# SoLU's first two tiles begin inside attention, and attention's row sums come from a column of ones

**Profiler page.** One profiled execution on the slowest core, in us unless ns is written; L12 is line 12 of the kernel. 1 busy time (PEld: TensorE's weight loads), 2 busy tenths in 40 slices (PEclk: granted clock), 3 DMA queues, 4 the chain that ended last, 5 costly groups with the idle time before them and its releaser, 6 DMA issues. The chain is left out here.

```text
span 724.3 us, 12862 instructions
## 1 busy us (share of the span) xinstructions
PE 639.8 (88%) x4596; PEld 575.3 (79%) x4596; DVE 443.0 (61%) x784; ACT 404.5 (56%) x767; POOL 293.3 (40%) x277
## 2 busy tenths in 40 slices
PE   2899999999999999689999998834998999999993
PEld 1798989898999999468888887724887989888883
DVE  5479898988889897074664654362653336555620
ACT  3388888888888898155446455112553335445520
POOL 3247676767776874652430100003133030431221
PEclk9999999999999999799999999965999999999998
DMA  4745455545555330521210000008566255665310
GB/s 122 211 110 138 112 152 138 152 121 144 132 154 143 89 88 3 184 108 59 73 44 29 14 15 30 14 15 305 165 230 211 88 175 179 231 216 199 118 34 13
DMA packets 37380, 86.11 MB, mean 119 GB/s; under 512 B 6719, under 2 KB 8895, under 8 KB 37314
## 3 DMA queue, kind: packets, MB, share of 16 engines
q1 hardware_dynamic: 33474, 75.78, 35.6%
q0 software_dynamic: 3840, 9.45, 3.9%
HBM read 53.74 MB, written 12.58 MB: 92 GB/s over the span
## 5 line engine op out<-in xcount | busy, mean ns | idle before, releaser
L448 DVE TENSOR_TENSOR p_lo<-t_ps,p_hi 128x384 f16<-128x384 f32 x192 | 104.0, 548 | 17.3 <-ACT p_hi L328 17.2
L328 ACT ACTIVATE p_hi<-t_ps 128x384 f16<-128x384 f32 x192 | 91.4, 488 | 40.6 <-PE t_ps L558 40.1
L443 DVE TENSOR_REDUCE neg_max<-s_ps 128x1 f32<-128x768 f32 x96 | 91.6, 954 | 20.0 <-PE s_ps L547 19.2
L558 PE MATMUL t_ps<-consts,p_exp 128*128 128x128 f32 x576 | 94.5, 280 | 8.8 <-DVE p_lo L448 7.7
L547 PE MATMUL s_ps<-KK,QQ 128*128 128x384 f32 x384 | 93.4, 366 | 0.0
L570 PE MATMUL pv_ps<-v_cut,p_hi 128*128 128x192 bf16 x576 | 90.0, 246 | 0.7 <-ACT pv_sb L328 0.5
L1242 POOL DMA_INDIRECT out<-x_t,info x24 | 24.3, 1011 | 161.8 <-ACT x_t L1251 125.5
L352 ACT ACTIVATE p_exp<-s_ps,neg_max 128x768 f32<-128x768 f32 x96 | 86.6, 902 | 1.7 <-DVE neg_max L443 1.7
L571 PE MATMUL pv_ps<-v_cut,p_lo 128*128 128x128 bf16 x576 | 87.4, 219 | 0.0
L558 PEld LDWEIGHTS t_ps<-consts,p_exp 128*128 128x128 f32 x576 | 70.7, 146 | 18.6 <-issue 11.8
L547 PEld LDWEIGHTS s_ps<-KK,QQ 128*128 128x128 f32 x384 | 64.7, 195 | 0.2 <-issue 0.2
(11 more groups left out here) (216 smaller groups left out, 1713.9 us busy)
## 6 DMA issues: line engine op xcount, KB each, us to landing
w_raw<-in_w SPq DMA_DIRECT2D x40, 512.0 KB, 3.9
x_t<-in_w SPq DMA_DIRECT2D x24, 512.0 KB, 3.6
QQ<-qk_hi SPq DMA_DIRECT2D x32, 192.0 KB, 3.2
KK<-qk_hi SPq DMA_DIRECT2D x32, 192.0 KB, 3.7
qk<-in_qT SPq DMA_DIRECT2D x16, 192.0 KB, 3.9
qk<-in_kT SPq DMA_DIRECT2D x16, 192.0 KB, 4.3
QQ<-qk_lo SPq DMA_DIRECT2D x16, 192.0 KB, 4.0
KK<-qk_lo SPq DMA_DIRECT2D x16, 192.0 KB, 4.0
```

The costliest lines, as they stand in the source:

```text
L328: return nc.scalar.activation(out, in_, ACT.Copy, **kw)
L443: V.tensor_reduce(neg_max[:, g % PB:g % PB + 1], both(s_ps[g % 2]), AX.XY, ALU.max, negate=True).then_inc(max_done, 1)
L448: V.tensor_tensor(p_lo[g % PB][:, TH * i:TH * (i + 1), :], t_ps[i][:, 0:HALF].rearrange("p (k q) -> p k q", q=P), p_hi[g % PB][:, TH * i:T ...
L558: ins = nc.tensor.transpose(t_ps[i][:, P * k:P * (k + 1)], p_exp[g % PX][:, P * kt:P * (kt + 1)], ident)
```

**Starting point.**

| what | before |
|---|---|
| median of 3 runs | 724.65 us (724.56 to 728.5) |
| profiled execution, its own time / span | 726.12 us / 724.3 us |
| PE busy | 639.8 us (88%) |
| DVE busy | 443.0 us (61%) |
| ACT busy | 404.5 us (56%) |
| POOL busy | 293.3 us (40%) |
| mean granted TensorE clock | 0.963 |

**Task.**

```python
def _attn_ref(q, k, v, centroids):             # 2 batches, 8 heads, 768 tokens, head_dim 64
    q_n, k_n, c_n = (t / (norm(t) + 1e-06) for t in (q, k, centroids))
    q_assign = argmax(q_n @ c_n.T); k_assign = argmax(k_n @ c_n.T)     # 16 clusters
    scores = where(q_assign == k_assign, q @ k.T / sqrt(D), -1e9)
    attn = exp(scores - max(scores))
    attn = attn / (sum(attn) + 1e-09)
    return attn @ v

def _moe_ref(x, w_in, w_out, g_ln):            # x: 1536 x 512, d_ff 1024
    h = x @ w_in
    e = exp(h - max(h)); sm = e / (sum(e) + 1e-09)
    solu = h * sm
    ln = (solu - mean(solu)) / sqrt(var(solu) + 1e-06) * g_ln
    return ln @ w_out

# then _moe2_ref: gate, top-1 of 8 experts, w1, relu, w2, weighted by the gate
# out = _moe2_ref(_moe_ref(rows of _attn_ref), ...)
```

**Modification.** SoLU's PSUM tensors, x buffers, small tiles and semaphores move into a class made before attention, and attention uses the same PSUM banks. Tile 0's up is issued on TensorE before attention's last tile, tile 1's up after it; tile 0's maximum, exp, normalise, square root and transposes and tile 1's maximum run at the end of attention's block. The last head does the transposes of the pair before it at its tiles 0 and 1 instead of 3 and 4. V's cut parts get one more column, of ones, so that PV gives the row sums; the exp has no accumulator any more, and the sums (an upper and a lower part, and 1e-9 in a fixed third column) are added by a reduction one head's step later. The expert stage takes the same x buffers, in a new layout.

```diff
+class SoluStart:
+    STEPS = 11
+    def __init__(self, nc, sb, psum, sem, x_t, win, xs, ident):
...
+        self.h_ps = [psum(f"h_ps{s}", [P, self.NB, 512]) for s in range(2)]
+        self.lnt_ps = psum("lnt_ps", [P, 2, 512])
+        self.one_ps = [psum(f"one_ps{s}", [P, 512]) for s in range(2)]
...
# methods cut_x_high, cut_x_low, exps, square_root, top, normalise, up, turn_ln:
# SoLU's own functions of before, moved here with the same instructions and waits
# attention
+        VW = 3 * D + 1
-        v_cut = [sb(f"v_cut{s}", [P, T, 3 * D], BF16) for s in range(2)]
+        v_cut = [sb(f"v_cut{s}", [P, T, VW], BF16) for s in range(2)]
-        pv_sb = [sb(f"pv_sb{s}", [P, T, 3 * D], F32) for s in range(2)]
+        pv_sb = [sb(f"pv_sb{s}", [P, T, VW + 1], F32) for s in range(2)]
-        s_ps = [psum(f"s_ps{i}", [P, 2, 512]) for i in range(2)]
-        t_ps = [psum(f"t_ps{i}", [P, 512]) for i in range(2)]
-        pv_ps = psum("pv_ps", [P, 512])
-        misc = psum("misc", [P, 512])
+        s_ps = start.h_ps
+        t_ps = [start.lnt_ps[:, i, :] for i in range(2)]
+        pv_ps, misc = start.one_ps
+        first_e, first_z = (dense_raw[r][:, :].rearrange("p (b n) -> p b n", n=512) for r in range(2))
+        first_ln = dense_raw[0][:, :].rearrange("p (c t) -> p c t", t=P)
# pair_of
+            first = 0 if h == HEADS - 1 else TH
+            if h >= 3 and h % 2 == 1 and first <= t < first + 2:
+                return (h - 3) // 2, t - first
# gpsimd, at the end
+            for i in range(2):
+                start.cut_x_low(pool, i, i)
             normalise(HEADS - 1)
+            start.cut_x_low(pool, 2, 0)
# scalar: exps(g)
-                if t == 0 and h >= 2:
-                    act.wait_ge(inverse, 2 * (h - 1))
                 nc.scalar.activation(as_banks(p_exp[g % PX][:, :]), both(s_ps[g % 2]), ACT.Exp,
-                                     bias=neg_max[:, g % PB:g % PB + 1],
-                                     accum_out=denom[h % 2][:, t:t + 1]).then_inc(exp_done, 1)
+                                     bias=neg_max[:, g % PB:g % PB + 1]).then_inc(exp_done, 1)
# scalar: the loop and its end
+                    if g == G - 3:
+                        for i in range(2):
+                            start.cut_x_high(act, i, i)
+            act.wait_ge(dense_step, dense_steps(PIECES))
+            start.exps(act, 0, 0, first_e)
             for i in range(2):
                 x_out(HEADS // 2 - 1, i)
+            start.cut_x_high(act, 2, 0)
+            start.square_root(act, 0)
# vector
-                dve.wait_ge(exp_done, T * (h + 1))
+                dve.wait_ge(pv_out, T * (h + 1))
-                V.tensor_scalar(denom[s][:, :], denom[s][:, :], 1e-9, None, ALU.add).then_inc(inverse, 1)
+                V.tensor_reduce(denom[s][:, :], pv_sb[s][:, :, 3 * D:VW + 1], AX.X, ALU.add).then_inc(inverse, 1)
+                V.memset(v_cut[s][:, :, 3 * D:VW], 1.0)
+                V.memset(pv_sb[s][:, :, VW:VW + 1], 1e-9)
-                    if t == T - 1:
-                        invert(h)
+                    if t == LAG and h >= 1:
+                        invert(h - 1)
+            start.top(dve, 0, 0)
+            invert(HEADS - 1)
+            dve.wait_ge(dense_step, dense_steps(PIECES))
+            start.normalise(dve, 0, 0, first_e, first_z, first_ln)
+            start.top(dve, 1, 1)
# tensor
-                    mm(pv_ps[:, 0:3 * D], p_hi[g % PB][:, kt, :], vc[:, kt, :], start=kt == 0, stop=False)
-                    ins = mm(pv_ps[:, D:3 * D], p_lo[g % PB][:, kt, :], vc[:, kt, D:3 * D], start=False,
+                    mm(pv_ps[:, 0:VW], p_hi[g % PB][:, kt, :], vc[:, kt, :], start=kt == 0, stop=False)
+                    ins = mm(pv_ps[:, D:VW], p_lo[g % PB][:, kt, :], vc[:, kt, D:VW], start=False,
+                if g == G - 2:
+                    pe.wait_ge(exp_done, G - 1)
+                    start.up(pe, 0, 0)
+            pe.wait_ge(exp_done, G)
+            start.up(pe, 1, 1)
             for i in range(2):
                 turn_x(HEADS // 2 - 1, i)
+            pe.wait_ge(lo_done, 2 * G)
+            start.turn_ln(pe, 0, first_ln)
# solu_block: cuts, up(0), up(1), top(0), top(1), exps(0), normalise(0), root(0), turn_ln(0) left out;
# the rest calls start's methods
-            pe.wait_ge(gate_in, 16)
+                if below(i, 1):
+                    pe.wait_ge(gate_in, 16)
# experts
-        xs = [sb(f"ex_{p}", [P, KC, PAIR], F32R) for p in ("hi", "lo")]
+        # xs comes in as [P, 2, KC, P]; the pair is xs[p][:, :, c, :]
```

More of the change, by code:

```diff
@@ L28, in const_layout, with cut_x_high, cut_x_low, exps @@
     return out, at
-def attention(nc, a, x_t, win, wout, consts, const_at):
+class SoluStart:
+    STEPS = 11
+    def __init__(self, nc, sb, psum, sem, x_t, win, xs, ident):
+        self.nc, self.win, self.xs, self.ident = nc, win, xs, ident
+        self.KC, self.FF = win[0].shape[1], win[0].shape[2]
+        self.FC, self.NB = self.FF // P, self.FF // 512
+        self.x_tiles = x_t[:, :, :].rearrange("p (c b) s -> p c (b s)", c=self.KC)
+        self.NT = self.x_tiles.shape[2] // P
+        self.neg_top = sb("neg_top", [P, 1], F32)
+        self.den = sb("den", [P, 2], F32)
+        self.stats = sb("stats", [P, self.NB, 6], F32)
+        self.mv = sb("mv", [P, 2], F32)
+        self.root = sb("root", [P, 5], F32)
+        self.hold = sb("s_hold", [P, 1], F32)
+        self.h_ps = [psum(f"h_ps{s}", [P, self.NB, 512]) for s in range(2)]
+        self.lnt_ps = psum("lnt_ps", [P, 2, 512])
+        self.one_ps = [psum(f"one_ps{s}", [P, 512]) for s in range(2)]
+        self.xs_hi_done, self.xs_lo_done = sem("xs_hi_done"), sem("xs_lo_done")
+        self.h_full, self.top_done, self.e_done = sem("h_full"), sem("top_done"), sem("e_done")
+        self.step, self.root_done, self.lnt_full = sem("ln_step"), sem("root_done"), sem("lnt_full")
+    def cut_x_high(self, act, i, s):
+        if not (isinstance(i, int) and i < 2):
+            act.wait_ge(self.h_full, i - 1)
+        self.nc.scalar.activation(self.xs[0][:, s, :, :], self.x_tiles[:, :, bass.ts(i, P)],
+                                  ACT.Copy).then_inc(self.xs_hi_done, 1)
+    def cut_x_low(self, pool, i, s):
+        pool.wait_ge(self.xs_hi_done, i + 1)
+        self.nc.gpsimd.tensor_tensor(self.xs[1][:, s, :, :], self.x_tiles[:, :, bass.ts(i, P)],
+                                     self.xs[0][:, s, :, :], ALU.subtract).then_inc(self.xs_lo_done, 1)
+    def exps(self, act, i, s, e_sb):
+        act.wait_ge(self.top_done, i + 1)
+        if not (isinstance(i, int) and i == 0):
+            act.wait_ge(self.step, self.STEPS * (i - 1) + 3)
+        self.nc.scalar.activation(e_sb, self.h_ps[s][:, :, :], ACT.Exp, bias=self.neg_top[:, 0:1],
+                                  accum_out=self.den[:, 0:1]).then_inc(self.e_done, 1)
+    def square_root(self, act, i):
+        act.wait_ge(self.step, self.STEPS * i + 6)
+        self.nc.scalar.activation(self.root[:, 1:2], self.root[:, 0:1], ACT.Sqrt).then_inc(self.root_done, 1)
+    def top(self, dve, i, s):
+        dve.wait_ge(self.h_full, i + 1)
+        self.nc.vector.tensor_reduce(self.neg_top[:, :], self.h_ps[s][:, :, :], AX.XY, ALU.max,
+                                     negate=True).then_inc(self.top_done, 1)
+    def normalise(self, dve, i, s, e_sb, z, ln):
+        V, den, stats, mv, root, step = self.nc.vector, self.den, self.stats, self.mv, self.root, self.step
+        k = [self.STEPS * i]
+        def chain(ins):
+            ins.then_inc(step, 1)
+            k[0] = k[0] + 1
+            dve.wait_ge(step, k[0])
+        dve.wait_ge(self.e_done, i + 1)
+        chain(V.tensor_scalar(den[:, 1:2], den[:, 0:1], 1e-9, None, ALU.add))
+        chain(V.reciprocal(den[:, 1:2], den[:, 1:2]))
+        chain(V.scalar_tensor_tensor(z, e_sb, den[:, 1:2], self.h_ps[s][:, :, :], ALU.mult, ALU.mult))
+        for b in range(self.NB - 1):
+            V.bn_stats(stats[:, b, :], z[:, b, :])
+        chain(V.bn_stats(stats[:, self.NB - 1, :], z[:, self.NB - 1, :]))
+        V.memset(self.hold[:, :], 0.0)
+        chain(V.bn_aggr(mv[:, :], stats[:, :, :]))
+        chain(V.tensor_scalar(root[:, 0:1], mv[:, 1:2], 1e-6, None, ALU.add))
+        dve.wait_ge(self.root_done, i + 1)
+        chain(V.reciprocal(root[:, 2:3], root[:, 1:2]))
+        chain(V.scalar_tensor_tensor(root[:, 3:4], root[:, 0:1], root[:, 2:3], root[:, 1:2], ALU.mult, ALU.add))
+        chain(V.tensor_scalar(root[:, 3:4], root[:, 3:4], 0.5, None, ALU.mult))
+        chain(V.reciprocal(root[:, 4:5], root[:, 3:4]))
+        if not (isinstance(i, int) and i == 0):
+            dve.wait_ge(self.lnt_full, i)
+        chain(V.tensor_scalar(ln, z.rearrange("p b (c t) -> p (b c) t", t=P), mv[:, 0:1], root[:, 4:5],
+                              ALU.subtract, ALU.mult))
+    def up(self, pe, i, s):
+        pe.wait_ge(self.xs_hi_done, i + 1)
+        if not (isinstance(i, int) and i < 2):
```

(108 more changed lines are left out.)

1 line of the change is left out of this document (removed).

**Estimate beforehand.** TensorE was taken to bound the kernel while it has work, with none at the seam between attention and SoLU. 724.65 less 8.3 (seam) less 1.5 (attention, 2 gained against 0.5) gave 714.8 us, range 708.5 to 720.5.

**Effect.** New time over old: 0.991, so faster.

| what | before | after |
|---|---|---|
| median | 724.71 us (6 runs, 722.1 to 728.5) | 718.91 us (6 runs, 717.02 to 719.82) |
| ratio, 95% interval | | 0.991 (0.9889 to 0.993) |
| profiled execution, its own time / span | 726.12 / 724.3 us | 717.02 / 715.2 us |
| PE, DVE, ACT, POOL busy | 639.8, 443.0, 404.5, 293.3 us | 636.6, 432.9, 397.0, 294.8 us |

What follows compares the result with a forecast made beforehand.

Steps and rivals of the forecast that it cites:

- up(2) starts at about 307.7: Seam between attention and SoLU: SoLU tile 2's up starts there instead of at 316.03, 8.3 us earlier, through to the end.
- the walk: TensorE's forecast timeline at the seam from about 285: first up to 290.6, attention to 295, second up to 300.5, transposes to about 302.
- 2 us gained: Attention: ScalarE no longer reads the accumulator, 0.21 us in each of 96 tiles, mostly hidden behind TensorE; 2 us allowed.
- 0.5 us for the added columns: Attention's PV matmuls: the added columns cost 0.5 us, set against the 2 us allowed as gain.
- The root stands in ScalarE's queue: Seam, tile 0: root behind the last x copies, so ln's transposes come at about 306.5 after some 4.5 us idling.
- The way to a slower kernel: PV matmuls: 193-element bf16 rows read slower, 0.03 us on each of 576, adds 17 us, gives 732 us.

**Why the prediction was right, and where its sum was not.**

**The main cause.** The kernel is 0.9% faster because SoLU's first two tiles begin inside attention. The larger part is that 11 us of TensorE's work, the up products of these tiles (up(0) and up(1) below), now run where TensorE would wait for the last head's PV result to go through ScalarE and GpSimd and back. With the early start alone, the sums left as they were, the kernel took 718.61 us beside 726.02 (ratio 0.9897, 0.9833 to 0.9962); the changed kernel with the two products issued after attention's last transposes took 724.36 us beside 725.91 (0.9976), and TensorE again stood still for 3.97 us before the transposes of x. In the traces the stretch between the two stages takes 82.78 us with the sums changed and no early start, 78.77 with all of the start but the place of the two products, and 73.84 in the changed kernel: 4.9 of 8.9 us are the place of the products (with tile 0's maximum and exp, which follow them), and 4.0 us come with the rest of the start, which no longer has the gate's load, the cuts of x and the stage boundary in front of the first products. Each is one trace.

**The forecast of 714.8 us (708.5 to 720.5) was too low by 4.1 us; the measured 718.91 lies inside the range.** The gain of 0.9% (0.7 to 1.1) falls in the class "within 1%", which had a chance of 0.24, and not in "faster by over 1%", which had 0.70. Two terms of the sum were mis-sized, both in the same direction: by the traces the seam gave 2.3 us less than forecast and attention's 14 middle heads 3.1 us less, 5.4 us together, where the medians show 4.1.

**"up(2) starts at about 307.7, 8.3 us earlier, and from there the shift reaches the end."** The trace of the changed kernel shows 308.04, which looks like a hit and was partly luck: the first head of that execution was 3.96 us shorter than in the profile before, which the forecast did not have in its sum. Counted from the same point of the last head (tile 90's maximum) to SoLU's fifth tile, the seam gave 6.0 us. From up(0)'s start to up(2)'s the walk said 22.7 us and the trace has 24.7. Up(0) took 6.5 us (283.31 to 289.79) and not 5.6, of which 0.61 us was a wait for GpSimd's low part of x. The transposes of ln took 1.94 us and not the 1.2 of the walk: they followed 4.46 us of idling, and with the root moved ahead, when they did not wait, the same eight took 1.06 us. A step of 0.47 us at the stage boundary was left out. That the shift reaches the end held: SoLU's tiles 4 to 11 take 92.32 us beside 92.53.

**"In attention I allow 2 us gained against 0.5 us for the added columns."** Nothing was gained. The change of the sums alone made the kernel 0.27% slower (ratio 1.0027, 0.9996 to 1.0058), and 14 heads in its trace took 230.51 us beside 228.80. The columns were sized well, 0.49 us over these heads. The saved 0.21 us per tile on ScalarE shows up nowhere in these 14 heads. What the sum left out is VectorE, which has no gap in the third tile of a head, when it picks the clusters: there the inversion was put, and the step grew from 2.46 to 2.72 us, the next from 2.58 to 2.88. The end of a stall of every second head (an addition that took 2.5 us beside GpSimd) gave most of that back. The later reciprocal also costs at the seam, a cost that the sum had at nothing: GpSimd came 4.2 us later in the last head, up(0) waited 0.61 us for it, and the seam gives 6.0 us where the start alone gives 7.3; without the start the new sums made the seam 2.9 us longer (82.78 us beside 79.84).

**"The root stands in ScalarE's queue behind the last x copies, so the transposes of ln come after some 4.5 us of idling that costs the clock."** Right, in place and in size: 4.46 us. With that one instruction, and the table load of 1.28 us before it, moved ahead of the copies the wait was gone, the seam 3.8 us shorter, and the kernel took 717.04 us beside 725.91.

**The way to a slower kernel, reads of 193-element rows slowed by 0.03 us each.** It did not happen: the mean of these matmuls went from 246 to 248 ns, and with the column alone the kernel took 726.76 us beside 726.02.

**What stays open.** The interval of the sums' cost (-0.3 to 4.2 us) touches zero, so its size rests on the traces. In seven traces the end of SoLU took between 30.5 and 33.1 us, which does not follow the edits. The first head took 17.0 us in the two kernels with neither the start nor the new sums and 13.0 to 14.9 us in the five others, among them 1.7 us apart in two with the same instructions there. So part of it is chance, and whether the rest is a gain of the change is open: the medians differ by 5.8 us, the seam and the 14 heads account for 4.4. Which steps of the early start bring the 4.0 us that do not hang on the place of the products was not tried either.

**What to carry to other kernels.**

Where one stage ends in a chain through several engines and the next begins with matmuls that need nothing of that chain's result, put those matmuls into the wait; share the banks and buffers to be able to. Then look again at the order of every other engine's queue at the seam, since one short instruction behind copies that it does not need can hold up the next step: here it cost 3.8 us.

A saving on an engine that is not the bottleneck, here 0.21 us in each of 96 tiles, can bring nothing, and what replaces it lands somewhere: look at what the receiving engine does in just that tile, and at who waits for the result when it comes later. And before a difference of two traces is explained, cut both at the same instructions: a stretch that no edit touched tells how much of it may be chance.

**What the runs showed of the hardware.**

- TensorE's level at the start differs from run to run. Four score matmuls of 384 columns took 1.63 us at 28.64 in the trace before and 0.96 us at 28.37 in that of the changed kernel, and 1.63 us at 28.71 in the trace of the kernel with the two products issued late, whose instructions there are those of the changed kernel. That is the step between 1.2 and 2.4 GHz, and the granted clock in the profile says 1.00 for 28 to 33 us in both. The Trainium skill, "TensorE: Matmul & The Clock Gate", section "Part 1: The HAM clock gate", says that the number of slow matmuls at the start varies between runs of one kernel; the traces here agree. So in these traces matmul durations, not the clock column, tell the level there.
- A VectorE tensor_scalar on six elements per lane took 2.52 us while GpSimd ran a tensor_tensor of 2.37 us, and 0.16 us alone. A tensor_reduce of the cluster choice (lg_rank<-lg_eq, 128x12<-128x192) took 0.35 us in the kernel before in all 16 heads, in 13 of which it ran wholly inside a tensor_tensor of GpSimd. The small reduction of the sums, 0.15 to 0.17 us, never met GpSimd at work and says nothing on this. The Trainium skill, "SBUF — State Buffer", section "Who interferes with whom", says that tensor_scalar can take a port pair that GpSimd shares, held for a whole instruction, and that tensor_reduce never contends on this chip; the slow addition and the reduction of the cluster choice agree with both.
- One more column in a PV matmul of 192 cost 2 ns in the mean (246 to 248 ns, over 576 matmuls), with rows of an odd number of bf16 elements.
